# The last group of attention tiles in two parts, and a signal of its own for the first token tile of the last step

## The chip, the cores and the metric

One core of a Trainium2 chip (trn2) runs the whole program. The metric is the device time of one execution in microseconds; what is quoted is the median of several runs. A profile of one execution stands beside it. All data is fp32; fp32r is the format in which TensorE takes an fp32 operand in one pass, and the kernel splits operands into a high and a low part to keep precision.

## The reference

Three stages, each fed by the one before.

```python
# attention: B, H, S, D = 2, 8, 768, 64, 16 clusters per head
q_assign = argmax(q_n @ c_n.T); k_assign = argmax(k_n @ c_n.T)    # normalised rows
scores = scale * q @ k.T, set to -1e9 where q_assign != k_assign
attn = softmax(scores) @ v
x = attn as 1536 tokens of 8 * 64 = 512 features
# mixture of experts: E = 8, F = 1024, one expert per token
logits = (x / |x|) @ emb_n.T / tau
e = argmax(logits); gate = softmax(logits)[e]
x = gate * (relu(x @ w1[e]) @ w2[e])
# layer: d_ff = 2048
h = x @ w_in
g = (a0 + a1 h + a2 h^2 + a3 h^3) / (1 + |b0||h| + |b1| h^2 + 1e-6)
out = g @ w_out
```

## The kernel before

The program gives each engine its own instruction stream, and semaphores set the order between them. Where a line says `wait_ge(name, n)`, that engine stops there until the count is reached, and all that stands behind it in its stream waits too.

**Attention** goes head by head through 16 heads (two batches of eight), each with 768 queries as six tiles of 128. A tile's scores (`scores`, L350) go to two PSUM banks that alternate (banks 0 and 1, banks 2 and 3), VectorE takes the row maximum, ScalarE the exponential (`PR`), TensorE transposes it in two halves, ScalarE copies the transposed weights as the high part (`PTH`, L651) and VectorE subtracts for the low part (`PTL`, L1040). Three tiles make a group (`GT` = 3), so a head has two groups and the whole has `GROUPS` = 32. A group ends with four steps, all in PSUM bank 7 (`obank`): `values` on TensorE (L364, twelve matmuls of 384 columns: six key tiles, high and low), `store` on ScalarE (L635, a copy to `OS`), `back` on TensorE (L380, three products with `EB`, which turns the result to one row per token and adds the token's products with the expert vectors), and `normalise` on VectorE (L984, a multiply by the reciprocal row sums into `XO`). For all groups but the last one these steps are woven into the tiles of the next. The last group stands alone after the last tile (L468 to L470, L699, L1092 to L1093). `values` waits for the low parts of all three tiles and for `xo_done` of the group before, since both use bank 7.

**The router** then runs on VectorE with three helps from ScalarE and one from TensorE (L1098 on): the logits of the last head are added, the largest chosen (`choices`), the squares of the last head's features (`SQ`, computed by ScalarE at L706 after it has loaded the table for square roots at L700) are summed, the tokens get their positions in a list sorted by expert, and GpSimd scatters the 1536 rows to HBM in twelve indirect DMAs (L892). `xo_done` at `GROUPS` also lets SyncE ask for the weights of expert 1 (L260).

**The experts** run over chunks of 256 sorted tokens: load, scale, transpose, first product, second product.

**The layer** takes 6 chunks (`NCH`) of 256 tokens. Each chunk has eight steps (`PAIRS`), one for each 256 hidden features: `first_product`, the rational function on ScalarE, VectorE and GpSimd, and three steps later (`LAG`) `second_product` (L544), which adds to bank 6 for the first tile of 128 tokens (six matmuls) and to bank 7 for the second (six more) and signals `g4_done` once, after both. At the end of a chunk `results` copies bank 6 on ScalarE (L762) and bank 7 on VectorE (L1206), VectorE also copies the two columns of token numbers for the chunk (`tok_now`), and GpSimd writes the rows to `out` with an indirect DMA for each token tile (`send`, L904), the first after `o_act`, the second after `o_dve`, both after `idx_done`.

Of the kernel before, what the change touches and what calls it, by code (L numbers as in the profile page):

```python
# [6 lines left out]
ALU = mybir.AluOpType  # L7
ACT = mybir.ActivationFunctionType
AX = mybir.AxisListType

P = 128
B, H, S, D = 2, 8, 768, 64
C = 16
HEADS = B * H
HP = HEADS // 2
JT = S // P
# [7 lines left out]
NCH = TOK // CH  # L24
PAIRS = FF // CH
HW = D + E
GCOL, TCOL = H * HW, H * HW + 1
XW = H * HW + 2
GT = 3
HG = JT // GT  # L30
GROUPS = HEADS * HG
# [21 lines left out]
def program(nc, q, k, v, cent, emb, tau, w1, w2, w_in, w_out, coef_a, coef_b, cst, tokid, out, dbg=None):  # L53
# [4 lines left out]
    with ExitStack() as ctx:  # L58
# [3 lines left out]
        def sem(name):  # L62
            return ctx.enter_context(nc.semaphore(name))
# [35 lines left out]
        XO = esb("XO", [P, NT, XW])  # L99
# [9 lines left out]
        EB = esb("EB", [P, H, HW])  # L109
# [3 lines left out]
        VS = [esb(f"VS{i}", [P, JT, 2, D], F32R) for i in range(2)]  # L113
# [5 lines left out]
        PTH = [esb(f"PTH{i}", [P, JT, GT * P], F32R) for i in range(2)]  # L119
        PTL = [esb(f"PTL{i}", [P, JT, GT * P], F32R) for i in range(2)]  # L120
        OS = esb("OS", [P, GT * P])
        NM = esb("NM", [P, 2, JT])
        SM = esb("SM", [P, 2, JT])
        RS = esb("RS", [P, GT])
# [29 lines left out]
        OUT = sb("OUT", [P, 2, DM])  # L154
# [5 lines left out]
        PS = ctx.enter_context(nc.psum_tensor("PS", [P, 8, 512], F32))  # L160
# [6 lines left out]
        prep_pe, s_done, pt_done, pv_done, back_done = (sem(n) for n in ("prep_pe", "s_done", "pt_done", "pv_done", "back_done"))  # L167
        qkt_done, op_done, vs_done = (sem(n) for n in ("qkt_done", "op_done", "vs_done"))
        arg_step, onehot_done, oh_done, oht_done, pool_ready = (sem(n) for n in ("arg_step", "onehot_done", "oh_done", "oht_done", "pool_ready"))
        max_done, exp_done, pth_done, ptl_done = (sem(n) for n in ("max_done", "exp_done", "pth_done", "ptl_done"))  # L170
        os_done, rs_done, xo_done = sem("os_done"), sem("rs_done"), sem("xo_done")
        raw_in = [[sem(f"raw_in{n}_{i}") for i in range(4)] for n in range(2)]
        w_high, w_high_act, w_low = sem("w_high"), sem("w_high_act"), sem("w_low")
        tau_in, xs_scaled = sem("tau_in"), sem("xs_scaled")
# [4 lines left out]
        yh_done, yl_done, g3_done, g4_done = (sem(n) for n in ("yh_done", "yl_done", "g3_done", "g4_done"))  # L179
        ah_done, u_done, t_done, root_done, r0_done = (sem(n) for n in ("ah_done", "u_done", "t_done", "root_done", "r0_done"))  # L180
        q_done, v_done, w_done, n_done, r_done, gg_done = (sem(n) for n in ("q_done", "v_done", "w_done", "n_done", "r_done", "gg_done"))
        gh_done, gl_done, o_act, o_dve, idx_done = (sem(n) for n in ("gh_done", "gl_done", "o_act", "o_dve", "idx_done"))

        def features(rows):
# [136 lines left out]
        def _(pe):  # L321
# [42 lines left out]
            def values(g, par, grp, part):  # L364

                y = HG * g + grp
                if part == 0:
                    pe.wait_ge(ptl_done, 2 * GT * (y + 1))
                    pe.wait_ge(vs_done, 2 * g + 2)
                    if needed(y):  # L370

                        pe.wait_ge(xo_done, y)
                for kt in range(3 * part, 3 * part + 3):
                    vs = VS[par][:, kt, :, :].rearrange("p a d -> p (a d)")
                    nc.tensor.matmul(obank[:, 0:GT * P], vs, PTH[grp][:, kt, :], start=(kt == 0), stop=False)  # L375
                    last = nc.tensor.matmul(obank[:, 0:GT * P], vs, PTL[grp][:, kt, :], start=False, stop=(kt == JT - 1))  # L376
                if part:
                    last.then_inc(pv_done, 1)

            def back(g, grp):  # L380

                pe.wait_ge(os_done, HG * g + grp + 1)
                for t in range(GT):
                    last = nc.tensor.matmul(obank[:, t * HW:(t + 1) * HW], OS[:, t * P:(t + 1) * P],  # L384
                                            EB[:, bass.ds(g % H, 1), :].rearrange("p a w -> p (a w)"), start=True, stop=True)
                last.then_inc(back_done, 1)
# [78 lines left out]
            with pe.Fori(1, HP - 1) as pr:  # L465
                steps(2 * pr)
            steps(HEADS - 2, end=True)
            for part in range(2):  # L468
                values(HEADS - 1, 1, 1, part)
            back(HEADS - 1, 1)  # L470
            if dbg is not None:
                return

# [70 lines left out]
            def second_product(c, j, start):  # L544
                s = PAIRS * c + j
                pe.wait_ge(gl_done, s + 1)
                if start:
                    pe.wait_ge(w_low, 8 * (E + 1) + j + 1)
                for t in range(2):
                    if j == 0 and needed(c):  # L550

                        pe.wait_ge((o_act, o_dve)[t], c)
                    for f in range(2):
                        g = 2 * (j % 4) + f
                        tok = slice(t * P, (t + 1) * P)
                        m = slice(f * DM, (f + 1) * DM)
                        last = cut_products(PS[:, 6 + t, :], HH[:, g, tok], HL[:, g, tok], HIGH[1][:, j, m], LOW[1][:, j, m],
                                            j == 0 and f == 0, j == PAIRS - 1 and f == 1)
                last.then_inc(g4_done, 1)

            def first_products():
# [28 lines left out]
        def _(act):  # L590
# [44 lines left out]
            def store(g, grp):  # L635
                act.wait_ge(pv_done, HG * g + grp + 1)
                nc.scalar.activation(OS[:, :], obank[:, 0:GT * P], ACT.Copy).then_inc(os_done, 1)
# [58 lines left out]
            with act.Fori(1, HP - 1) as pr:  # L696
                steps(2 * pr)
            steps(HEADS - 2, end=True)
            store(HEADS - 1, 1)  # L699
            nc.scalar.activation(warm[:, :], ident[:, 0:1], ACT.Sqrt)  # L700
            if dbg is not None:
                return


            act.wait_ge(xo_done, GROUPS)
            nc.scalar.activation(SQ[:, :, :], XO[:, JT:NT, (H - 1) * HW:(H - 1) * HW + D], ACT.Square).then_inc(r_act, 1)  # L706
            act.wait_ge(r_dve, SUMMED)
# [52 lines left out]
                                     ACT.Copy).then_inc(gh_done, 1)  # L760

            def results(c):  # L762
                act.wait_ge(g4_done, 8 * c + 8)

                act.wait_ge(rows_sent, 16 * NT + 32 * c)
                nc.scalar.activation(OUT[:, 0, :], PS[:, 6, :], ACT.Copy).then_inc(o_act, 1)
# [155 lines left out]
        def _(dve):  # L922
# [61 lines left out]
            def normalise(g, grp):  # L984
                y = HG * g + grp
                dve.wait_ge(rs_done, 2 * y + 2)
                dve.wait_ge(back_done, y + 1)
                nc.vector.tensor_tensor(XO[:, bass.ds(JT * (g // H) + GT * grp, GT), bass.ds(HW * (g % H), HW)],
                                        obank[:, 0:GT * HW].rearrange("p (j d) -> p j d", d=HW),
                                        RS[:, :].unsqueeze(2).to_broadcast([P, GT, HW]), ALU.mult).then_inc(xo_done, 1)  # L990
# [99 lines left out]
            normalise(HEADS - 1, 0)  # L1090
            dve.wait_ge(xo_done, GROUPS - 1)
            inverse_sums(HEADS - 1, 1, 1)  # L1092
            normalise(HEADS - 1, 1)  # L1093
            if dbg is not None:
                return


            dve.wait_ge(xo_done, GROUPS)  # L1098
            dve.wait_ge(numbers_in, 48)
            last_head = slice((H - 1) * HW + D, H * HW)  # L1100
# [103 lines left out]
                                        ALU.subtract).then_inc(yl_done, 1)  # L1204

            def results(c):  # L1206
                dve.wait_ge(g4_done, 8 * c + 8)

                dve.wait_ge(rows_sent, 16 * NT + 32 * c)
                nc.vector.tensor_copy(OUT[:, 1, :], PS[:, 7, :]).then_inc(o_dve, 1)  # L1210
                dve.wait_ge(tok_in, 16)
                nc.vector.tensor_copy(tok_now[:, :], tok_sorted[:, bass.ds(2 * c, 2)]).then_inc(idx_done, 1)

            def layer_chunk(c, cpar, start=False, end=False):
                for j in range(PAIRS):
# [63 lines left out]
```

## Time and profile before

| | |
|---|---|
| median of 3 runs | 811.92 us (809.16 to 816.36) |
| the profiled execution | 810.35 us |
| its span, first to last instruction | 808.5 us |
| TensorE busy (matmuls) | 744.6 us, 92% |
| VectorE busy | 608.6 us, 75% |
| ScalarE busy | 466.9 us, 58% |
| GpSimd busy | 348.1 us, 43% |
| mean granted TensorE clock | 0.968 |

In the rows, PE is TensorE and PEld its weight loads, DVE is VectorE, ACT is ScalarE, POOL is GpSimd, SP is SyncE. A row of the timeline gives the start, the duration, the engine, the line and the operation; where neighbours are merged, "x6" tells how many, and the duration is from the first start to the last end. A matmul's duration holds its way through the array, so successive ones overlap; their starts tell the pace. A bracket tells how long the engine had been idle and what ended that.

### The profile page before, as it was taken

To read this page: it belongs to the slowest core of one execution; us is meant where nothing else is said; L and a number is where in the kernel's file an instruction comes from. 1 tells how busy PE (TensorE), PEld (TensorE's weight loads), DVE (VectorE), ACT (ScalarE), POOL (GpSimd) and SP (SyncE) were. 2 spreads that over 40 slices of the span, in tenths; PEclk is the share of its full clock that TensorE was granted. 3 is DMA by queue.
4 is the path that set the end of the run, shared out by engine and by line. 5 is a ranking of instruction groups with operands and counts; after the bars stand their busy time and mean duration, and the time that the engine had idled before them with its cause. 6 is when DMAs were issued, how large, how long until landed. Compare 5 with 4: busy or idle time off the path is not lost.

```text
span 808.5 us, 15460 instructions
## 1 busy us (share of the span) xinstructions
PE 744.6 (92%) x5289; PEld 694.3 (86%) x5290; DVE 608.6 (75%) x977; ACT 466.9 (58%) x884; POOL 348.1 (43%) x330
## 2 busy tenths in 40 slices
PE   7999999999999830899999999989999999999996
PEld 4899999999998720899999999979989999999995
DVE  5789888998888861456676666799987877777773
ACT  5677787787778840221222211467776767777672
POOL 3767667675665018014454344542232222222232
PEclk9899999999999975799999999999999999999999
DMA  9311111111210056134466544730000000000000
GB/s 268 88 31 35 35 46 32 29 39 29 49 39 1 1 174 239 60 124 173 179 237 237 202 160 171 252 106 1 0 28 1 27 1 1 26 0 26 0 26 27
DMA packets 67907, 64.66 MB, mean 80 GB/s; under 512 B 30872, under 2 KB 53528, under 8 KB 67872
## 3 DMA queue, kind: packets, MB, share of 16 engines
q1 hardware_dynamic: 65024, 57.29, 22.1%
q0 software_dynamic: 1920, 6.70, 2.1%
q8 instruction: 19, 0.31, 0.2%
q10 hardware_dynamic: 928, 0.23, 0.1%
q14 instruction: 16, 0.13, 0.0%
HBM read 56.92 MB, written 7.29 MB: 79 GB/s over the span
## 4 chain that ended last, share of the span: by engine, by line
PE 47%; issue 24%; DVE 15%; POOL 9%; ACT 2%; DMA 1%; POOLq 0%; DVEq 0%; SPq 0%; ACTq 0%
PE PS L489 8%; PE PS L490 8%; PE PS L491 8%; PE PS L401 6%; POOL HL L901 6%; DVE NM L953 3%; PE PS L360 3%; PE PS L361 3%; PE PS L375 2%; PE PS L376 2%; PE PS L342 2%; DVE PTL L1040 2%; POOL xs_dram L892 2%; POOL out L910 1%; PE PS L384 1%
## 5 line engine op out<-in xcount | busy, mean ns | idle before, releaser
L489 PE MATMUL PS<-XH,w_high 128*128 128x256 f32 x640 | 183.0, 286 | 5.6 <-DVE XL L1163 2.5
L490 PE MATMUL PS<-XL,w_high 128*128 128x256 f32 x640 | 182.6, 285 | 0.0
L491 PE MATMUL PS<-XH,w_low 128*128 128x256 f32 x640 | 182.6, 285 | 0.0
L825 POOL TENSOR_SCALAR w_high<-w_raw 128x1024 fp32r<-128x1024 f32 x76 | 95.3, 1273 | 134.0 <-DMA w_raw<-in_moe_w 108.7
L901 POOL TENSOR_TENSOR HL<-U,HH 128x512 fp32r<-128x512 f32 x48 | 62.5, 1303 | 186.5 <-ACT HH L759 186.5
L489 PEld LDWEIGHTS PS<-XH,w_high 128*128 128x128 f32 x640 | 124.1, 194 | 8.5 <-issue 4.9
L490 PEld LDWEIGHTS PS<-XL,w_high 128*128 128x128 f32 x640 | 124.2, 194 | 1.7
L491 PEld LDWEIGHTS PS<-XH,w_low 128*128 128x128 f32 x640 | 124.1, 194 | 0.0
L1040 DVE TENSOR_TENSOR PTL<-PS,PTH 128x384 fp32r<-128x384 f32 x192 | 98.1, 551 | 31.0 <-ACT PTH L651 30.7
L1024 DVE TENSOR_TENSOR w_low<-w_raw,w_high 128x1024 fp32r<-128x1024 f32 x80 | 112.0, 1429 | 9.3 <-issue 9.2
L651 ACT ACTIVATE PTH<-PS 128x384 fp32r<-128x384 f32 x192 | 84.8, 489 | 47.2 <-PE PS L401 46.7
L953 DVE TENSOR_REDUCE NM<-PS 128x1 f32<-128x768 f32 x96 | 90.9, 947 | 1.5 <-PE PS L361 1.5
L401 PE MATMUL PS<-consts,PR 128*128 128x128 f32 x576 | 83.7, 281 | 6.4 <-ACT PR L624 4.7
L624 ACT ACTIVATE PR<-PS,NM 128x768 f32<-128x768 f32 x96 | 86.9, 905 | 1.9 <-DVE NM L953 1.9
L734 ACT ACTIVATE HH<-PS 128x512 fp32r<-128x512 f32 x32 | 19.2, 599 | 109.3 <-PE PS L491 109.3
L489 PE MATMUL PS<-w_high,HH 128*128 128x512 f32 x192 | 75.7, 394 | 4.7 <-POOL HL L901 3.1
L401 PEld LDWEIGHTS PS<-consts,PR 128*128 128x128 f32 x576 | 66.9, 145 | 15.1 <-ACT PR L624 6.3
L490 PE MATMUL PS<-w_low,HH 128*128 128x512 f32 x192 | 75.3, 392 | 0.0
L491 PE MATMUL PS<-w_high,HL 128*128 128x512 f32 x192 | 74.8, 390 | 0.0
L360 PE MATMUL PS<-B,A 128*128 128x512 f32 x192 | 73.8, 384 | 0.9 <-POOL A L866 0.9
L489 PE MATMUL PS<-HH,w_high 128*128 128x256 f32 x256 | 73.2, 286 | 0.0
L490 PE MATMUL PS<-HL,w_high 128*128 128x256 f32 x256 | 72.5, 283 | 0.0
(174 smaller groups left out, 1699.0 us busy)
## 6 DMA issues: line engine op xcount, KB each, us to landing
w_raw<-in_moe_w SPq DMA_DIRECT2D x64, 512.0 KB, 8.1
xs<-xs_dram SPq DMA_DIRECT2D x9, 578.0 KB, 7.3
w_raw<-in_moe_w_in SPq DMA_DIRECT2D x8, 512.0 KB, 7.6
w_raw<-in_moe_w_out SPq DMA_DIRECT2D x8, 512.0 KB, 5.9
QK<-in_q SPq DMA_DIRECT2D x16, 192.0 KB, 3.0
V<-in_v SPq DMA_DIRECT2D x16, 192.0 KB, 2.4
QK<-in_k SPq DMA_DIRECT2D x15, 192.0 KB, 3.2
xs_dram<-zeros SPq DMA_DIRECT2D x1, 578.0 KB, 3.5
```

The lines of the kernel that those rows point to most:

```text
L360: nc.tensor.matmul(o[:, lo:hi], A1[par][:, cols], B1[par][:, lo:hi], start=True, stop=False)
L401: last = nc.tensor.transpose(pt_bank[hf][:, j * P:(j + 1) * P], PR[i % 2][:, c:c + P], ident)
L489: nc.tensor.matmul(o, wh, xh, start=first, stop=False)
L490: nc.tensor.matmul(o, wh, xl, start=False, stop=False)
L491: return nc.tensor.matmul(o, wl, xh, start=False, stop=last)
L624: nc.scalar.activation(PR[i % 2][:, :], s_bank(i % 2), ACT.Exp, bias=NM[:, par, i:i + 1], accum_out=SM[:, par, i:i + 1]).then_inc(exp_done, 1)
L651: nc.scalar.activation(PTH[grp][:, 3 * hf:3 * hf + 3, at:at + P], pt_bank[hf].rearrange("p (a q) -> p a q", a=3), ACT.Copy).then_inc(pth_d ...
L825: return nc.gpsimd.tensor_scalar(HIGH[par][:, p, :], RAW[par][:, p, :], 1.0, 0.0, ALU.mult, ALU.add)
L901: nc.gpsimd.tensor_tensor(HL[:, g:g + 2, :].rearrange("p a t -> p (a t)"), U[j % 2][:, :], HH[:, g:g + 2, :].rearrange("p a t -> p (a t)") ...
L953: nc.vector.tensor_reduce(NM[:, par, i:i + 1], s_bank(i % 2), AX.X, ALU.max, negate=True).then_inc(max_done, 1)
L1024: nc.vector.tensor_tensor(LOW[par][:, p, :], RAW[par][:, p, :], HIGH[par][:, p, :].bitcast(F32), ALU.subtract).then_inc(w_low, 1)
L1040: nc.vector.tensor_tensor(PTL[i // GT][:, 3 * hf:3 * hf + 3, at:at + P], pt_bank[hf].rearrange("p (a q) -> p a q", a=3), PTH[i // GT][:, 3 ...
```

## The change

It has two parts.

**The last group.** The last three query tiles of the last head no longer go through `values`, `store`, `back` and `normalise` as one group in bank 7. Tiles 0 and 1 of the group go first: twelve matmuls of 256 columns into bank 0, a copy of 256 columns, two products into bank 2, a multiply of 144 columns. Tile 2 follows: twelve matmuls of 128 columns into bank 1, a copy, one product into bank 3, a multiply of 72 columns. The matmuls of the first part wait only for the low parts of their two tiles. TensorE's order is matmuls of part 0, of part 1, product of part 0, of part 1. The first multiply signals a new semaphore, `last_part`, the second `xo_done`; the router's readers wait for both.

**The last step.** In the last chunk's last step `second_product` signals `left_done` after the six matmuls of the first token tile, and ScalarE's `results` waits for that alone. VectorE's `results` copies the token numbers ahead of the output tile in all chunks; in the last chunk it does so without waiting for the matmuls.

```diff
-            for part in range(2):
-                values(HEADS - 1, 1, 1, part)
-            back(HEADS - 1, 1)
+
+            def last_values(n, t0, t1):
+
+                pe.wait_ge(ptl_done, 2 * (GROUPS * GT - GT + t1))
+                for kt in range(JT):
+                    vs = VS[1][:, kt, :, :].rearrange("p a d -> p (a d)")
+                    nc.tensor.matmul(PS[:, n, 0:(t1 - t0) * P], vs, PTH[1][:, kt, t0 * P:t1 * P], start=(kt == 0), stop=False)
+                    last = nc.tensor.matmul(PS[:, n, 0:(t1 - t0) * P], vs, PTL[1][:, kt, t0 * P:t1 * P], start=False, stop=(kt == JT - 1))
+                last.then_inc(pv_done, 1)
+
+            def last_back(n, t0, t1):
+
+                pe.wait_ge(os_done, GROUPS + n)
+                for t in range(t0, t1):
+                    last = nc.tensor.matmul(PS[:, 2 + n, (t - t0) * HW:(t - t0 + 1) * HW], OS[:, t * P:(t + 1) * P], EB[:, H - 1, :],
+                                            start=True, stop=True)
+                last.then_inc(back_done, 1)
+            last_values(0, 0, GT - 1)
+            last_values(1, GT - 1, GT)
+            last_back(0, 0, GT - 1)
+            last_back(1, GT - 1, GT)
@@ second_product
+                    if isinstance(c, int) and c == NCH - 1 and j == PAIRS - 1 and t == 0:
+                        last.then_inc(left_done, 1)
                 last.then_inc(g4_done, 1)
@@ ScalarE
-            store(HEADS - 1, 1)
+            for n, t0, t1 in ((0, 0, GT - 1), (1, GT - 1, GT)):
+
+                act.wait_ge(pv_done, GROUPS + n)
+                nc.scalar.activation(OS[:, t0 * P:t1 * P], PS[:, n, 0:(t1 - t0) * P], ACT.Copy).then_inc(os_done, 1)
             nc.scalar.activation(warm[:, :], ident[:, 0:1], ACT.Sqrt)
+            act.wait_ge(last_part, 1)
             act.wait_ge(xo_done, GROUPS)
@@ results on ScalarE
-                act.wait_ge(g4_done, 8 * c + 8)
+                if isinstance(c, int) and c == NCH - 1:
+                    act.wait_ge(left_done, 1)
+                else:
+                    act.wait_ge(g4_done, 8 * c + 8)
@@ VectorE
-            normalise(HEADS - 1, 1)
+            dve.wait_ge(rs_done, 2 * GROUPS)
+            for n, t0, t1 in ((0, 0, GT - 1), (1, GT - 1, GT)):
+                dve.wait_ge(back_done, GROUPS + n)
+                nc.vector.tensor_tensor(XO[:, JT + GT + t0:JT + GT + t1, (H - 1) * HW:H * HW],
+                                        PS[:, 2 + n, 0:(t1 - t0) * HW].rearrange("p (j d) -> p j d", d=HW),
+                                        RS[:, t0:t1].unsqueeze(2).to_broadcast([P, t1 - t0, HW]), ALU.mult).then_inc((last_part, xo_done)[n], 1)
+            dve.wait_ge(last_part, 1)
             dve.wait_ge(xo_done, GROUPS)
@@ results on VectorE
-                dve.wait_ge(g4_done, 8 * c + 8)
+                if not isinstance(c, int) or c < NCH - 1:
+                    dve.wait_ge(g4_done, 8 * c + 8)
                 dve.wait_ge(rows_sent, 16 * NT + 32 * c)
-                nc.vector.tensor_copy(OUT[:, 1, :], PS[:, 7, :]).then_inc(o_dve, 1)
                 dve.wait_ge(tok_in, 16)
                 nc.vector.tensor_copy(tok_now[:, :], tok_sorted[:, bass.ds(2 * c, 2)]).then_inc(idx_done, 1)
+                if isinstance(c, int) and c == NCH - 1:
+                    dve.wait_ge(g4_done, 8 * c + 8)
+                nc.vector.tensor_copy(OUT[:, 1, :], PS[:, 7, :]).then_inc(o_dve, 1)
```

## Rows read from the trace of the kernel before

**Rows 1.** The page: TensorE's busy time, share and instructions; the chain that ended last.

```profile
PE 744.6 (92%) x5289; PEld 694.3 (86%) x5290; DVE 608.6 (75%) x977; ACT 466.9 (58%) x884; POOL 348.1 (43%) x330
...
PE 47%; issue 24%; DVE 15%; POOL 9%; ACT 2%; DMA 1%; POOLq 0%; DVEq 0%; SPq 0%; ACTq 0%
```

**Rows 2.** Timeline, 285 to 292.5 us, all engines: the end of attention.

```profile
285.51 0.79 PE L384 MATMUL PS<-EB,OS 128*128 128x72 f32 x6
...
286.16 1.02 DVE L1040 TENSOR_TENSOR PTL<-PS,PTH 128x384 fp32r<-128x384 f32 x2 [0.68 <-ACT PTH L651]
...
287.10 0.37 DVE L988 TENSOR_TENSOR XO<-PS,RS 128x216 f32<-128x216 f32 x1
...
287.62 0.41 PE L375 MATMUL PS<-PTH,VS 128*128 128x384 f32 x1 [1.32 <-DVE XO L988]
...
289.61 0.34 PE L376 MATMUL PS<-PTL,VS 128*128 128x384 f32 x1
289.98 0.49 ACT L637 ACTIVATE OS<-PS 128x384 f32<-128x384 f32 x1 [2.98 <-PE PS L376]
290.49 1.28 ACT L700 ACT_TABLE_LOAD   x1
...
290.53 0.89 PE L384 MATMUL PS<-EB,OS 128*128 128x72 f32 x6 [0.58 <-ACT OS L637]
291.52 0.38 DVE L988 TENSOR_TENSOR XO<-PS,RS 128x216 f32<-128x216 f32 x1 [3.63 <-PE PS L384]
291.79 0.20 ACT L700 ACTIVATE warm<-consts 128x1 f32<-128x1 f32 x1
...
291.94 0.52 ACT L706 ACTIVATE SQ<-XO 128x384 f32<-128x384 f32 x1
291.94 0.21 DVE L1101 TENSOR_TENSOR LG<-LG,XO 128x48 f32<-128x48 f32 x1
```

**Rows 3.** Timeline, 292 to 300 us: the sum over squares, the first row scatter.

```profile
293.64 0.55 DVE L1110 TENSOR_REDUCE t<-SQ 128x6 f32<-128x384 f32 x1
...
299.52 1.15 POOL L892 DMA_INDIRECT xs_dram<-XO,pos_i  x1 [34.31 <-DVE XO L1139]
```

**Rows 4.** Timeline, 798 to 808.5 us: the last step and the last writes.

```profile
798.62 0.50 PE L489 MATMUL PS<-w_high,HH 128*128 128x512 f32 x1 [0.24 <-POOL HL L901]
...
799.88 0.39 PE L491 MATMUL PS<-w_high,HL 128*128 128x512 f32 x1
...
801.25 0.39 PE L491 MATMUL PS<-w_high,HL 128*128 128x512 f32 x1
801.67 0.60 ACT L766 ACTIVATE OUT<-PS 128x512 f32<-128x512 f32 x1 [4.48 <-PE PS L491]
801.67 0.69 DVE L1210 COPY OUT<-PS 128x512 f32<-128x512 f32 x1 [5.14 <-PE PS L491]
802.28 0.16 DVE L1212 COPY tok_now<-tok_sorted 128x2 int32<-128x2 int32 x1
803.24 0.98 POOL L910 DMA_INDIRECT out<-OUT,tok_now  x1 [4.68 <-DVE tok_now L1212]
804.53 0.96 POOL L910 DMA_INDIRECT out<-OUT,tok_now  x1 [0.30 <-issue]
```

**Rows 5.** Two stretches: length, busy by engine with counts, granted clock, DMA share, GB/s.

```profile
328.00:334.00 6.00, 5.92 (x27) 5.93 (x28) 1.23 (x1) 0.40 (x1) 0.00 (x0) 0.50 0.01 3
334.00:340.00 6.00, 6.00 (x51) 6.00 (x51) 3.64 (x4) 2.32 (x5) 0.00 (x0) 0.98 0.04 3
```

**Rows 6.** Narrow matmuls: six transposes in the timeline; the group by form.

```profile
277.01 0.82 PE L401 MATMUL PS<-consts,PR 128*128 128x128 f32 x6
...
L401 PE MATMUL PS<-consts,PR 128*128 128x128 f32 x576 | 83.7, 281 | 6.4 <-ACT PR L624 4.7 <-DVE PTL L1040 0.2
```

**Rows 7.** Timeline at the first chunk boundary of the layer, VectorE and TensorE.

```profile
586.89 0.68 DVE L1210 COPY OUT<-PS 128x512 f32<-128x512 f32 x1
...
589.07 0.40 PE L489 MATMUL PS<-w_high,HH 128*128 128x512 f32 x1
```

More of the change, by code:

```diff
@@ L170, in program @@
         max_done, exp_done, pth_done, ptl_done = (sem(n) for n in ("max_done", "exp_done", "pth_done", "ptl_done"))
-        os_done, rs_done, xo_done = sem("os_done"), sem("rs_done"), sem("xo_done")
+        os_done, rs_done, xo_done, last_part = sem("os_done"), sem("rs_done"), sem("xo_done"), sem("last_part")
         raw_in = [[sem(f"raw_in{n}_{i}") for i in range(4)] for n in range(2)]
@@ L181, in program @@
         q_done, v_done, w_done, n_done, r_done, gg_done = (sem(n) for n in ("q_done", "v_done", "w_done", "n_done", "r_done", "gg_done"))
+        left_done = sem("left_done")
         gh_done, gl_done, o_act, o_dve, idx_done = (sem(n) for n in ("gh_done", "gl_done", "o_act", "o_dve", "idx_done"))
```

## The prediction

> **What bounds the kernel now.** I read the page first: in [rows 1] TensorE is busy for 92% of the span, and the chain that ended last gives it 47%, with VectorE's 15% and GpSimd's 9% of single-file work beside it. So most of the kernel is a stream of matmuls, and outside that stream are a few places where one engine after another waits for a small result. The change touches two of them, which I then read in the timeline, instruction by instruction.
>
> The first is the end of attention [rows 2]. Reading down: the back-projection of tiles 0 to 2 of the last head is issued up to 286.0 us, VectorE ends the last low halves (PTL) at 286.16 + 1.02 = 287.18 and the normalisation of tiles 0 to 2 at 287.10 + 0.37 = 287.47. Only then does TensorE start the twelve matmuls of the last group (287.62), because they use the bank that this normalisation reads. They end at 289.61 + 0.34 = 289.95; ScalarE copies them (289.98 to 290.47), TensorE projects back (290.53 to 291.42), VectorE normalises (291.52 to 291.90), and the router starts at 291.94. So 1.3 us of TensorE lies idle before the group, and then 4.3 us go to four steps in single file.
>
> Behind it stands the router. VectorE runs it nearly without a pause: it takes the first sum over the squares at 293.64, and GpSimd issues the scatter of rows at 299.52 [rows 3]. Nothing in that stretch has an absolute time of its own: the scatter, the load of sorted rows, the transposes and the first expert each wait for the one before, and expert 1's weights are asked for by the same semaphore. A microsecond taken off before 291.94 therefore travels to the end.
>
> The second place is the end of the last chunk [rows 4]. The last step of the second product starts at 798.62; its first six matmuls are for the first token tile, the next six for the second. The sixth starts at 799.88 and the twelfth at 801.25 and ends at 801.64. Both engines wait for the twelfth and copy together from 801.67. ScalarE's copy ends at 802.27, VectorE's at 802.36, the token numbers at 802.44; GpSimd's first output scatter starts at 803.24, the second at 804.53, and the span ends at 808.5, 3.97 us after that.
>
> **Part one, the last group in two parts.** Removed: the wait for normalisation 0 and for tile 5's PTL ahead of tiles 3 and 4. Added: twelve more weight loads and matmuls, one more ScalarE copy, one more VectorE multiply.
> - Tiles 3 and 4: VectorE works in order, so tile 4's PTL lies before 286.16. TensorE can go on one spacing behind the back-projection, at about 286.15. A 256-column matmul takes its place every 6.00 / 51 = 0.118 us (second stretch of [rows 5]), so the twelfth starts at 287.45 and, lasting the 0.28 us of a matmul of short width [rows 6], ends at 287.73.
> - ScalarE's copy of 256 columns lies between 0.49 (384 columns) and the 0.20 of one column, both in [rows 2]; I take 0.39. It runs from 287.76 to 288.15, hidden by part two's matmuls.
> - Tile 5: PTL is there at 287.18, so TensorE doesn't stop: from 287.57, twelve matmuls of 128 columns. The trace has no such matmul with these operands (fp32r). The lower bound is the spacing of six 128-column transposes, (0.82 - 0.28) / 5 = 0.108 us [rows 6]. The upper is the spacing of 512 columns, (801.25 - 799.88) / 6 = 0.228 us [rows 4]. The 256-column spacing of 0.118 lies near the lower one, and fewer columns should not cost more, so I take 0.11: the last starts at 288.78 and ends at 289.06.
> - ScalarE copies 128 columns in about 0.29: 289.09 to 289.38. TensorE meanwhile does the first back-projection (four instructions of the kind whose six take 0.89 in [rows 2]): 288.9 to 289.5. The second (two instructions) runs from 289.44 to 289.83.
> - VectorE multiplies 144 columns (0.31, between 0.37 for 216 and the 0.20 of [rows 2] that is nearly all fixed) from 289.6 to 289.91, then 72 columns (0.24) from 289.94 to 290.18.
> The router's start moves from 291.90 to 290.18: **1.7 us**. With the first row's bounds: 0.108 gives 1.7; 0.228 adds 12 x 0.118 = 1.4 and leaves 0.3.
>
> What is late next is ScalarE. Its table load (1.28) and warm-up (0.20) follow its last copy [rows 2]: 289.4 to 290.9, past 290.18. The squares (0.52) then run from 290.9 to 291.4 instead of at once. VectorE asks for them 1.70 us after its start [rows 2, 3], at 291.9, so 0.5 us of cover is left and the cost is zero. The load has 1.28 us in this trace. The Trainium skill (ScalarE: Activation LUTs, What ACT_TABLE_LOAD costs) adds a drain of about 1.38 us for a switch, 2.66 in all; before the load in this trace there are 0.02 us. An estimate by the page would have the squares end at 292.8 and leave a gain of 0.8 rather than 1.7; the trace speaks against it.
>
> **Part two, the last step.** ScalarE now waits for the sixth matmul, which ends one 0.39 us matmul after 799.88, at 800.27 [rows 4]. Copy: 800.30 to 800.90. The token numbers are copied before, where VectorE had 5.14 us of idle time [rows 4], so they cost nothing there. GpSimd started 0.80 us after the last thing that it waited for (802.44 to 803.24); so now 800.90 + 0.80 = 801.70. The second scatter follows 804.53 - 803.24 = 1.29 later, at 802.99. It needs VectorE's copy, still at 802.36, which is there while GpSimd writes the first. Gain 804.53 - 802.99 = **1.5 us**. If GpSimd is quicker to wake, the second copy becomes the bound: 802.36 + 0.80 = 803.16, gain 1.4. If the two waits cost 0.2 more, 1.3.
>
> In all other chunks VectorE copies the token numbers ahead of the output, so the bank of the second token tile comes free 0.16 us later. At the first boundary it came free at 587.57, and the matmul that needs it starts at 589.07 [rows 7]: hidden by 1.5 us. Without that cover it would be 5 x 0.16 = 0.8 us. The new semaphore waits and increments are a few hundredths.
>
> **Sum.** 1.7 + 1.5 = 3.2 us. The profiled span of 808.5 becomes 805.3, and its execution of 810.35 becomes 807.15. That execution lies 1.6 under the median of the runs, 811.92; against this median the forecast is **811.92 - 3.2 = 808.7 us**, 0.4% less.
>
> **The rivals.**
> 1. *Narrow matmuls are dear.* The twelve of 128 columns take 0.228 each; the first part gives 0.3, the sum is 1.8: 810.1 us. For it: no row with these operands at that width. Against it: 256 columns already run at 0.118, near the load's own pace. The Trainium skill (FP8 and Floating Point Precision, TensorE Precision Notes) has true fp32 take four passes; an estimate from that for 128 columns at 2.4 GHz is 0.21 us. The trace shows one pass at 256 columns and can't show 128. Chance 0.15.
> 2. *The clock takes half of part one back.* TensorE's granted clock is 0.50 (1.2 GHz) from 328 to 334 us though it is 99% busy, and 0.98 from 334 to 340 [rows 5]: 27 matmuls in the first stretch against 51. If the rise stays where it is while the work starts 1.7 us earlier, 1.7 us more lie at half speed and 0.85 goes back: 809.6 us. If it comes sooner after the start than now, it gives back up to half of the 6 us, 3.0; I count with less than half of that, 1.2: 807.5. No row says which. Chance 0.12.
> 3. *Only the last step gains*, because the earlier router start meets something that doesn't move. Price: 1.7, time 810.4. Against it: every wait behind 291.94 that I followed is on its predecessor. Chance 0.08.
> 4. *Slower than before: the clock stays low in the first expert.* Each microsecond of dense work at half clock costs half of one, so all of 3.2 us is gone when the low stretch is 6.4 us longer, over 12.4 us from the work's start; at 14 us it would be 812.7. For it: TensorE still rests some 30 us ahead. Against it: 6 us is what this same rest led to. Chance 0.03.
>
> **How the numbers follow.** The forecast has 0.62; the rest goes to the rivals. The costs' bounds give 1.2 to 4.4 us less (0.3 or 2.0 from part one, 1.3 or 1.6 from part two, the clock giving 1.2 or taking 0.85 in a few cases), which is 807.5 to 810.7. The runs shown lie 7.2 us apart (809.16 to 816.36), so a median of three adds some 2 us on either side: the range is 805.0 to 812.2. A change of 1% (8 us) is about what a measurement of this kernel tells from none. Faster by that would need two and a half times my sum: 0.04. Slower by that would need rival 4 with over 20 us of low clock: 0.02. Within 1%: 0.94.
>
> **What would show it.** Right: the first VectorE instruction of the router about 1.7 us earlier, twelve narrow matmuls at 0.11, a squares instruction behind the table load with no VectorE idle before the sum over them, the scatter some 8 us after the router's start as now; at the end ScalarE's copy 1.4 us ahead of VectorE's and 0.8 us from its end to the first scatter. Wrong: narrow matmuls 0.2 apart (rival 1); the same start of the first expert, with other lengths until the clock rises (2, 4); an idle scatter or load of rows (3). The forecast falls if the experts and the layer, some 470 us of dense matmuls that the diff leaves alone, don't keep their length.

## The result

| | before | changed |
|---|---|---|
| median of 22 runs | 813.40 us (809.16 to 816.36) | 809.18 us (806.51 to 812.69) |
| ratio | | 0.9952, 95% interval 0.9939 to 0.9964 |
| span of the profiled execution | 808.5 us | 804.6 us |

The kernel is faster by 0.5%, between 2.9 and 5.0 us by the interval; 808.7 us and 3.2 us less were forecast.

The profile after is read at the same places as before. First the end of attention, the timeline of the changed kernel from 285.7 to 292.8 us:

```profile
285.74 0.79 PE L385 MATMUL PS<-EB,OS 128*128 128x72 f32 x6
...
286.32 0.37 PE L475 MATMUL PS<-PTH,VS 128*128 128x256 f32 x1
286.39 1.02 DVE L1068 TENSOR_TENSOR PTL<-PS,PTH 128x384 fp32r<-128x384 f32 x2 [0.68 <-ACT PTH L672]
...
287.33 0.37 DVE L1016 TENSOR_TENSOR XO<-PS,RS 128x216 f32<-128x216 f32 x1
...
287.71 0.28 PE L476 MATMUL PS<-PTL,VS 128*128 128x256 f32 x1
...
287.83 0.22 PE L475 MATMUL PS<-PTH,VS 128*128 128x128 f32 x1
...
288.03 0.38 ACT L723 ACTIVATE OS<-PS 128x256 f32<-128x256 f32 x1 [0.80 <-PE PS L476]
...
289.01 0.28 PE L476 MATMUL PS<-PTL,VS 128*128 128x128 f32 x1
289.13 0.97 PE L483 MATMUL PS<-EB,OS 128*128 128x72 f32 x6
289.33 0.28 ACT L723 ACTIVATE OS<-PS 128x128 f32<-128x128 f32 x1 [0.91 <-PE PS L476]
289.62 1.28 ACT L724 ACT_TABLE_LOAD   x1
289.84 0.52 DVE L1124 TENSOR_TENSOR XO<-PS,RS 128x144 f32<-128x144 f32 x2 [1.73 <-PE PS L483]
...
290.46 0.21 DVE L1135 TENSOR_TENSOR LG<-LG,XO 128x48 f32<-128x48 f32 x1
...
291.02 0.51 ACT L731 ACTIVATE SQ<-XO 128x384 f32<-128x384 f32 x1
...
292.16 0.55 DVE L1144 TENSOR_REDUCE t<-SQ 128x6 f32<-128x384 f32 x1
```

The first row answers to the first of [rows 2] and lies 0.23 us later, so distances from it are what to compare. The router's first instruction (L1135) follows at 4.72 us, where it was 6.43: 1.71 us gained. The pause of TensorE ahead of the last group is gone: the next matmul (L475) comes 0.58 us after the back-projection began and not 2.11. The squares now start 0.56 us after the router, behind the table load, and are ready at 291.53, when VectorE asks for them at 292.16. So this new neighbour costs nothing, with 0.6 us left.

Then the last step, the timeline from 796.1 us to the end:

```profile
796.11 0.50 PE L508 MATMUL PS<-w_high,HH 128*128 128x512 f32 x1 [0.25 <-POOL HL L929]
...
797.37 0.39 PE L510 MATMUL PS<-w_high,HL 128*128 128x512 f32 x1
...
797.80 0.60 ACT L794 ACTIVATE OUT<-PS 128x512 f32<-128x512 f32 x1 [3.12 <-PE PS L510]
...
798.74 0.39 PE L510 MATMUL PS<-w_high,HL 128*128 128x512 f32 x1
799.16 0.69 DVE L1249 COPY OUT<-PS 128x512 f32<-128x512 f32 x1 [5.06 <-PE PS L510]
799.17 0.98 POOL L938 DMA_INDIRECT out<-OUT,tok_now  x1 [3.11 <-ACT OUT L794]
800.62 0.96 POOL L938 DMA_INDIRECT out<-OUT,tok_now  x1 [0.47 <-issue]
```

ScalarE copies while the second tile's matmuls run, 1.36 us ahead of VectorE; in [rows 4] both began together. From the first row to the end of the span are 8.49 us, and were 9.88: 1.39 gained. The two scatters stand 1.45 us apart instead of 1.29.

That is 3.10 us in the two places of the change. The two profiled executions differ by 3.9. The rest is in the experts and the layer: from the first expert's first matmul to the last step it takes 469.48 us and not 470.54. These are two stretches of the changed kernel, the columns as in [rows 5]:

```profile
326.60:331.00 4.40, 4.37 (x20) 4.37 (x21) 1.23 (x1) 0.00 (x0) 0.00 (x0) 0.50 0.02 4
331.00:335.40 4.40, 4.40 (x39) 4.40 (x38) 2.00 (x3) 1.41 (x3) 0.00 (x0) 1.00 0.00 0
```

TensorE's work in the first expert began at 326.63 and its clock rose from 1.2 to 2.4 GHz 4.4 us later. In the kernel before it began at 328.08, and the rise came 6.2 us later. That is 1.8 us less at half speed. By the starts of the same matmuls it gave 0.8 of the 1.06: TensorE was 1.45 us earlier than in the kernel before at the expert's first matmul, and 2.22 us earlier once both ran at 2.4 GHz. The other 0.27 stands at the end of the experts, where one subtraction of VectorE lasts 1.59 us and not 1.85.

The trace of the changed kernel also has a stretch at 1.2 GHz that the trace before does not have, at the start of the layer:

```profile
539.20:542.60 3.40, 3.40 (x10) 2.62 (x9) 3.33 (x6) 1.95 (x4) 0.44 (x1) 0.50 0.02 5
```

It costs TensorE 1.43 us: at the first `second_product` of the layer (540.75 before, 538.26 now) TensorE is 2.49 us earlier than before, at that product's last matmul 1.06. But the total does not see it. At the first chunk boundary of the layer the kernel before had a pause, which takes the delay up:

```profile
587.61 0.47 PE L489 MATMUL PS<-w_high,HH 128*128 128x512 f32 x1 [1.61 <-ACT OUT L766]
```

```profile
585.12 0.47 PE L508 MATMUL PS<-w_high,HH 128*128 128x512 f32 x1
```

TensorE, now without a pause there, is 2.49 us earlier again. From the layer's first `second_product` to the last step it takes 257.87 us before and 257.85 now.

The sum over the whole span: the front 0.23 later, the last group 1.71, the stretch to the first expert 0.03 longer, experts and layer 1.06, the last step 1.39; together 3.9.

### The profile page after: what moved, and what is told of

Read it like the earlier page. It is cut to its first block, busy times and chain, and to the rows that moved or that the text cites. A ratio compares the mean times of both kernels' runs of the same rounds, so it can differ in the third digit from the quotient of the medians.

```text
span 804.6 us, 15490 instructions
## 1 busy us (share of the span) xinstructions
PE 745.5 (93%) x5301; PEld 695.0 (86%) x5302; DVE 607.0 (75%) x978; ACT 467.2 (58%) x885; POOL 348.8 (43%) x330
## 4 chain that ended last, share of the span: by engine, by line
PE 47%; issue 24%; DVE 15%; POOL 9%; ACT 2%; DMA 1%; POOLq 0%; DVEq 0%; SPq 0%; ACTq 0%
PE PS L508 8%; PE PS L509 8%; PE PS L510 8%; PE PS L402 6%; POOL HL L929 6%; DVE NM L981 3%; PE PS L361 3%; PE PS L362 3%; PE PS L343 2%; PE PS L376 2%; PE PS L377 2%; POOL xs_dram L920 2%; DVE PTL L1068 2%; PE PS L335 1%; PE PS L385 1%
## 5 line engine op out<-in xcount | busy, mean ns | idle before, releaser
L1052 DVE TENSOR_TENSOR w_low<-w_raw,w_high 128x1024 fp32r<-128x1024 f32 x80 | 110.2, 1407 | 9.2 <-issue 9.2
```

The costliest lines, as they stand in the source:

```text
L1052: nc.vector.tensor_tensor(LOW[par][:, p, :], RAW[par][:, p, :], HIGH[par][:, p, :].bitcast(F32), ALU.subtract).then_inc(w_low, 1)
```

## The experiments

All kernels of the study carry one more difference: the bounds of an expert's chunks, which are loaded from memory, are checked against their range on each engine's sequencer.

```diff
-            return [nc.values_load(table[0:1, r, bass.ds(e, 1)], engines=[eng.engine], min_val=bottom[r], max_val=top[r],
-                                   skip_runtime_bounds_check_because=WHY) for r in rows]
+            return [nc.values_load(table[0:1, r, bass.ds(e, 1)], engines=[eng.engine], min_val=bottom[r], max_val=top[r]) for r in rows]
```

So they are compared with each other, by their ratios to the kernel before measured on the same chip, and by distances in their traces.

**The base.** The kernel before with this difference alone.

> The kernel before, with one difference that all kernels of this study carry: the loads of an expert's bounds are followed by a check of their range on the engine's own sequencer. It is the base for the others. Both theories expect the same of it: the two places of the change keep their lengths (from the last back-projection of tiles 0 to 2 to the router's first instruction 6.4 us; from the last step's first matmul to the span's end 9.9 us), and the experts' part costs up to 5 us more.

Measured: 815.87 us (12 runs), ratio to the kernel before 1.0045 (1.0024 to 1.0066). In its trace the distance to the router is 6.47 us (291.63 to 298.10), from the last step to the end it is 9.95. The checks cost about 3.7 us (2.0 to 5.4). The waits of TensorE from 330 to 800 us show them: "issue", time in which it waited for nothing that the profile shows, is 5.1 us there.

```profile
PE PS L488 <- issue: 5.1, 3, 1.7
```

In the changed kernel without the checks the same row has 1.5 us, as in the kernel before:

```profile
PE PS L508 <- issue: 1.5, 3, 0.5
```

**The changed kernel with the checks**, twice, on two occasions.

> The changed kernel with the same range checks. Theory (the two gains are local and add up, 1.7 and 1.4, and what the profiled pair showed beyond them, some 0.8, is a stretch of low TensorE clock of another length): over many runs it is 3.1 us faster than the base. Rival (the earlier start shortens the low stretch each time): 3.9 or more.

> The changed kernel with the range checks once more, on the same chip as the next two, which start from it. Both theories: 3.1 us faster than the base of this study, so within 0.2% of the kernel before, and in the trace the same two distances as in the first run of it (4.7 us to the router, 8.5 us from the last step to the end).

Measured: 812.59 us, ratio 0.9996 (0.9977 to 1.0014), and 811.05 us, ratio 0.9977 (0.9960 to 0.9993). Against the base's ratio these are 0.49% and 0.68% less, 4.0 and 5.5 us, with intervals of some 2.3 us on either side; by the medians of the first occasion it is 3.3. The traces are sharper: 4.73 us to the router both times, 8.50 us from the last step to the end both times. These distances repeat within 0.05 us. What lies between them does not: from the first expert's first matmul to the last step it is 473.5 us in the base's trace, and 476.8 and 474.1 in these two, so the spans of single traces can't test a gain of 3 us. The totals don't reject 3.1 us by the first occasion and lie above it by the second; they can't choose between 3.1 and 3.9.

**Each part alone.**

> Only the last group in two parts; the last step as before. Theory: 1.7 us faster than the base, and in the trace 4.7 us from the last back-projection of tiles 0 to 2 to the router's first instruction. Rival (the clock adds to an earlier start): 2.5 us faster.

> Only the last step: its signal after the first token tile and the token numbers ahead of the output. Theory: 1.4 us faster than the base, all of it between the last step's first matmul and the span's end (8.5 us instead of 9.9); the experts' first low stretch of the clock has no reason to differ. Rival (the order of VectorE's two copies in the other chunks costs): up to 0.8 less.

Measured: part one alone 813.41 us, ratio 1.0011 (0.9994 to 1.0028), which is 0.34% or 2.8 us under the base; 4.72 us to the router, 9.92 from the last step to the end. Part two alone 813.77 us, ratio 1.0015 (0.9995 to 1.0034), 0.30% or 2.4 us under the base; 6.46 us to the router, 8.58 us from the last step to the end. In the traces each part moves its own distance and leaves the other's as it was, so they add. The totals are both above the theory's 1.7 and 1.4. They have some 2.3 us on either side, which holds the theory and the rival alike, so they can't choose.

**Which half of part one does it?** The change gives the last group banks of its own, and it splits the group. One kernel has only the banks, one only the split; both have the last step as before. These two, and the next two, were executed once, so only distances in their traces are read. Of the first, TensorE's part is shown; ScalarE and VectorE follow it with one copy and one multiply.

```diff
 # e3: banks 0 and 2, one group of three tiles
-            last_values(0, 0, GT - 1)
-            last_values(1, GT - 1, GT)
-            last_back(0, 0, GT - 1)
-            last_back(1, GT - 1, GT)
+            last_values(0, 0, GT)
+            last_back(0, 0, GT)
 # e4: two parts, but the old wait
                 pe.wait_ge(ptl_done, 2 * (GROUPS * GT - GT + t1))
+                pe.wait_ge(xo_done, GROUPS - 1)
```

> The last group in one piece, as before, but in banks 0 and 2 of its own, so that it no longer waits for the normalisation of the group before; the last step as before. Both theories are read from the first back-projection of tiles 0 to 2 to the router's first instruction: 6.43 us in the kernel before, 4.72 in the changed one. Theory (bank and split gain only together): the group still waits for tile 5's low parts, which end 0.29 us before that normalisation, so 6.1 us. Rival (the free bank is most of the gain): under 5.6 us.

> The last group in two parts in banks of their own, but the matmuls of each part wait for the normalisation of the group before as they did before the change; the last step as before. Same stretch. Theory: the first part starts 2.11 us after the back-projection instead of 0.58, everything behind it follows at the changed kernel's distance of 4.14 us, so 6.25 us, near the 6.43 of before: the split alone gives 0.2. Rival (the split is most of the gain, by shorter copies and products): under 5.6 us.

Measured: 6.09 us with the banks alone and 6.23 us with the split alone (291.22 to 297.45 in its trace). Against the 6.47 us of the base, which has the same checks, these are gains of 0.38 and 0.24 us, where both together give 1.74. Two lines of the kernel with the banks alone, from the timeline, show why:

```profile
286.66 1.02 DVE L1058 TENSOR_TENSOR PTL<-PS,PTH 128x384 fp32r<-128x384 f32 x2 [0.69 <-ACT PTH L666]
...
287.74 0.45 PE L473 MATMUL PS<-PTH,VS 128*128 128x384 f32 x1 [0.94 <-DVE PTL L1058]
```

The bank is free, but the undivided group still waits for the low parts of its youngest tile, 0.06 us behind their end. And in the kernel with the split alone the bracket of the first matmul of the last group names the old wait:

```profile
293.33 0.36 PE L474 MATMUL PS<-PTH,VS 128*128 128x256 f32 x1 [1.32 <-DVE XO L1010]
```

It starts 2.11 us after the back-projection began, as in the base (2.12), so the 0.24 us of the split alone are no wait at all: they come from the shorter steps behind that matmul, 4.12 us up to the router and not 4.35. There were two waits that end 0.3 us apart: the banks alone take one away and uncover the other, the split alone takes away only the one that ends first. Both rivals fall.

**What holds the second scatter?** The changed last step has 1.45 us between the scatters where the prediction had 1.29. Either VectorE's copy now binds, or GpSimd does something longer. One kernel shortens that copy to half of the columns, the other puts three copies to a scratch tile ahead of it.

```diff
 # e6
-                nc.vector.tensor_copy(OUT[:, 1, :], PS[:, 7, :]).then_inc(o_dve, 1)
+                cols = DM // 2 if isinstance(c, int) and c == NCH - 1 else DM
+                nc.vector.tensor_copy(OUT[:, 1, 0:cols], PS[:, 7, 0:cols]).then_inc(o_dve, 1)
 # e7
+                if isinstance(c, int) and c == NCH - 1:
+                    for n in range(1, 4):
+                        nc.vector.tensor_copy(U[0][:, 0:256], PS[:, 7, 0:256]).then_inc(left_done, 1)
+                        dve.wait_ge(left_done, 1 + n)
                 nc.vector.tensor_copy(OUT[:, 1, :], PS[:, 7, :]).then_inc(o_dve, 1)
```

> The changed kernel, but VectorE copies only half of the 512 columns of the last chunk's second token tile (the other half of these rows is left out). Read from the last step's first matmul to the end, 8.49 us in the changed kernel, and between the two last scatters, 1.45 us. Theory (the second scatter waits for VectorE's copy and starts 0.77 us after its end): the copy ends 0.3 us sooner, then the first scatter's own length binds, the distance is 1.29 us and the stretch 8.33. Rival (the 1.45 us lies in GpSimd): both stay.

> The changed kernel, but VectorE makes three copies of 256 columns to a scratch tile, one after another, before it copies the last chunk's second token tile. Theory: that copy ends about 1.2 us later, the second scatter starts 0.77 us after its end, and the span ends 1.2 us later. Rival (GpSimd sets the distance): the delay shows only above the first 0.3 us, and the start lies nearer than 0.77 us to the copy's end.

The end of the timeline with the short copy, then with the late copy:

```profile
808.71 0.43 DVE L1249 COPY OUT<-PS 128x256 f32<-128x256 f32 x1 [5.06 <-PE PS L509]
808.71 0.98 POOL L937 DMA_INDIRECT out<-OUT,tok_now  x1 [3.11 <-ACT OUT L793]
810.00 0.96 POOL L937 DMA_INDIRECT out<-OUT,tok_now  x1 [0.30 <-issue]
```

```profile
804.45 0.98 POOL L937 DMA_INDIRECT out<-OUT,tok_now  x1 [3.11 <-ACT OUT L793]
805.83 0.69 DVE L1252 COPY OUT<-PS 128x512 f32<-128x512 f32 x1
807.28 0.96 POOL L937 DMA_INDIRECT out<-OUT,tok_now  x1 [1.85 <-issue]
```

With the short copy the distance is 1.29 us and the last step to the end 8.35 us (8.33 expected). With the late copy the scatter starts at 807.28, 0.76 us after the copy's end at 806.52, and the last step to the end is 9.91 us. That is 1.42 more than in the changed kernel, where 1.2 was expected; the copy itself comes 1.39 later. So the second scatter starts at the later of two moments: 1.29 us after the first, or 0.77 us after VectorE's copy. The rival falls.

**The clock.** The profiled pair owed 0.8 us to TensorE's clock in the first expert. Three kernels keep TensorE busy while it would wait for the scattered rows, with matmuls whose result nobody reads (`idle` is the kernel's own helper for that, L433 in the kernel before).

```diff
 # e5 (e8: idle(8) behind transposes(0) as well)
+            pe.wait_ge(r_act, SQUARES)
+            idle(130)
             pe.wait_ge(table_done, 1)
             pe.drain().then_inc(tx_done, 1)
             transposes(0)
 # e9
+            pe.wait_ge(r_act, SQUARES)
+            idle(40)
             pe.wait_ge(table_done, 1)
             pe.drain().then_inc(tx_done, 1)
+            idle(88)
             transposes(0)
+            idle(8)
```

> The changed kernel, but TensorE runs 130 matmuls whose result nobody reads (bf16, 512 columns, bank 7) after the two small products of the router, while it would wait some 30 us for the scattered rows. Theory (the first expert's first 4 to 6 us run at 1.2 GHz because TensorE has rested, which costs half of that, and the eight transposes 1 us): 3 to 4 us faster than the changed kernel, granted clock 1.0 from 320 us on, the first expert's matmuls 0.12 us apart from the start. Rival (a pause of 2.5 us behind the transposes lets the clock fall again, or the extra matmuls delay the scatter): 1 us or less. This bears on the question of the prediction, how far the clock's low stretch moves the total.

> As the one before, with eight more such matmuls between the transposes and the first expert's first product. Theory (the clock holds over a pause of 2.5 us): the same time within 0.5 us. Rival (it falls there): 2 to 3 us faster than the one before.

Measured: 813.98 us, ratio 1.0009 (0.9986 to 1.0032) for the first, 811.31 us, ratio 0.9978 (0.9959 to 0.9998) for the second, on the chip where the changed kernel had 811.05. Neither is faster, so the theory of 3 to 4 us fell. The second is 2.5 us faster than the first, with as much on either side, where its theory ("the clock holds over the pause") expected the same time; the trace below decides against that theory. Two causes show in the first kernel's trace. ScalarE's first scaling of rows was late:

```profile
325.17 1.34 ACT L742 ACTIVATE xg<-xs 128x512 f32<-128x512 f32 x2 [27.12 <-PEq L526]
```

Its idle time ended with TensorE's drain (L526), which I had put behind all 130 matmuls; in the changed kernel it ends with the rows' transfer. From scatter to first expert were 29.4 us and not 28.6; in the second kernel too. And the clock fell behind the pause that follows the transposes, as the next work began. Four stretches of the first kernel: transposes, pause, first expert, the rest:

```profile
326.50:327.70 1.20, 1.09 (x8) 0.86 (x8) 0.00 (x0) 0.02 (x2) 0.00 (x0) 1.00 0.00 0
...
329.00:330.30 1.30, 0.00 (x0) 0.00 (x0) 0.97 (x1) 0.00 (x0) 0.00 (x0) 1.00 0.57 221
330.30:333.80 3.50, 3.49 (x16) 3.49 (x17) 1.23 (x1) 0.00 (x0) 0.00 (x0) 0.51 0.02 5
333.80:336.00 2.20, 2.20 (x21) 2.20 (x20) 0.39 (x1) 0.60 (x1) 0.00 (x0) 1.00 0.00 0
```

In the second kernel the first expert ran at 2.4 GHz from its start. The third kernel moves the drain ahead of most of the matmuls and fills the pause.

> The same extra matmuls, 40 ahead of TensorE's drain that lets ScalarE scale the first rows, 88 behind it and 8 in the later pause, so that the drain comes at about 304 us as it may and not at 325. Theory (the two kernels before lost 1.5 us because ScalarE waited for that drain, 27 us of idle that ended with TensorE's instruction and not with the rows' transfer): scatter to first expert 27.6 us instead of 28.6 in the changed kernel (transposes at 2.4 GHz), the first expert at 2.4 GHz from the start, in all 3 us faster than the changed kernel with range checks. Rival (the low stretch of the first expert costs little in the total, since the start of the layer waits for VectorE's and GpSimd's work): 1 us faster at most.

Measured: 808.24 us (806.07 to 813.29, 12 runs), ratio to the kernel before 0.9944 (0.9924 to 0.9963). Against the changed kernel with the same checks (0.9996 and 0.9977) that is 0.5% and 0.3% less, 4.2 and 2.7 us, each with some 2.2 us on either side. The rows' transfer releases ScalarE again, and the first expert runs at 2.4 GHz from its start:

```profile
321.37 1.34 ACT L744 ACTIVATE xg<-xs 128x512 f32<-128x512 f32 x2 [25.97 <-DMA xs<-xs_dram]
```

```profile
322.70:326.50 3.80, 2.82 (x16) 1.61 (x16) 1.23 (x1) 1.03 (x2) 0.69 (x1) 1.00 0.51 158
326.50:331.00 4.50, 4.45 (x37) 4.46 (x38) 1.87 (x3) 0.60 (x1) 0.00 (x0) 1.00 0.02 4
```

The rival (1 us at most) lies outside the interval of the first comparison and just inside that of the second. The traces speak against it too: from the first expert's first matmul to the layer's first `second_product` it takes 213.3 us here, and 218.9 and 216.2 in the two traces of the changed kernel with checks. Part of that is not the first expert: those traces have two stretches and one of 3.4 us at half speed further on in the experts, this one has none, and whether the extra matmuls have to do with it is open. One term was missed: scatter to first expert took 28.3 us, and not 27.6, since the transposes waited 0.54 us for ScalarE and the eight matmuls behind them did not end the wait for the split operands. This kernel is faster than the kernel before although it carries the checks. Without them, which wasn't run, it would by an estimate from these differences lie some 3 us under the changed kernel.

## Why the prediction was right

By its own steps, with the times of the trace after moved back by the 0.23 us of the later front:

| step | forecast | trace |
|---|---|---|
| first matmul of tiles 3 and 4 | 286.15 | 286.09 |
| its twelfth | 287.45 | 287.48 |
| copy of 256 columns | 0.39 | 0.38 |
| twelfth matmul of 128 columns | 288.78 | 288.78 |
| copy of 128 columns, start and length | 289.09, 0.29 | 289.10, 0.28 |
| first multiply | 289.6 | 289.61 |
| gain at the router | 1.7 | 1.71 |
| squares ready ahead of the demand | 0.5 | 0.6 |

The decision among unknown costs that carried it was the spacing of 128-column matmuls. It is (289.01 - 287.83) / 11 = 0.107 us, the 0.108 of the transposes in [rows 6], so rival 1 (0.228 each) is wrong. The table load of ScalarE starts at 289.62, where the copy ends at 289.61, and lasts 1.28 us. The Trainium skill (FP8 and Floating Point Precision, TensorE Precision Notes) gives true fp32 four passes; that describes these fp32r operands at 128 columns no more than at 256. The Trainium skill (ScalarE: Activation LUTs, What ACT_TABLE_LOAD costs) adds a drain of about 1.38 us to the load; the trace after does not show it either.

In the last step ScalarE's copy and the first scatter came where they were forecast (1.69 and 3.06 us after the step's first matmul, 1.68 and 3.08 forecast). The second scatter was put 1.29 us after the first, and came at 1.45. The working named the right bound, VectorE's copy plus 0.80, and put it aside for the case that GpSimd is quicker to wake; the slip was to say that the copy "is there while GpSimd writes the first" and so is free, although the 0.80 runs from the copy's end whatever GpSimd does meanwhile. The term was 1.5 and measured 1.39. Nothing hidden came out: at the first boundary of the layer VectorE's output copy ends at 585.23, and the matmul that needs its bank starts at 586.59; and the layer kept its length to 0.02 us, as said above.

The sum was 3.2; the two places give 3.10. The runs say 3.9, interval 2.9 to 5.0. In the profiled pair 0.8 of the surplus is the clock of the first expert, by the second branch of rival 2: the rise came sooner after the start of the work, by 1.8 us. Is that the change's doing? In the traces with the changed kernel's front the stretch from the first expert's start to the rise is 4.4, 4.4, 3.3, 4.5, 3.5 and 4.3 us. It is 6.2 in the kernel before, 4.9 in the base, 4.4 with part two alone, 3.1 with the banks alone, 5.4 with the split alone. It differs by 1.0 us between two executions of one kernel, and the two groups overlap; an effect of the change is neither shown nor excluded. Nor do the granted clocks of all executions decide it: the changed kernel has on average 53 us at 1.2 GHz (22 executions), the kernel before 55 (80 executions), and this difference of 2 us has a standard error of 1.2. So the sum is right, and whether the surplus in the medians (0.8 us) is more than noise stays open.

That the forecast of 808.7 us came within 0.5 us of the measured median is in part luck: it was taken off 811.92, the median of three runs, which lies 1.5 us under the 813.40 of 22, and the medians differ by 1.0 us more than the sum. The bounds ahead of the range don't come out of their own terms: 0.3 + 1.3 - 0.85 is 0.75 and 2.0 + 1.6 + 1.2 is 4.8, where 1.2 and 4.4 were written, and the 2.0 has no row. The result lies inside by either.

Rival 3 is wrong: the scatter followed the router's start at 7.57 to 7.59 us in every trace, and the first expert followed it at 28.5 to 28.8 us in every kernel that left TensorE idle there. Rival 4 is wrong: in no trace did the clock take more than 6.2 us from the first expert's start to rise, where it asked for over 12.4.

## What to carry to other kernels

When two waits end close together, removing the later one is worth about their distance, and removing the earlier one nothing; here they end 0.3 us apart, the two halves of part one gave 0.38 and 0.24 us alone and 1.74 together. Read for each the row of what would end last next. A small serial gain is best tested by the distance between two rows on either side of it, which repeated within 0.05 us while medians of 12 runs moved by 1.5. And ask of a wait that is put down as hidden whether its latency starts when the producer ends or when the consumer is free.

## What the runs showed of the hardware

- **An indirect DMA on GpSimd** of 128 rows starts 0.77 us after the end of the instruction on another engine that it waits for (0.80 before, 0.77 in the changed kernel for both scatters, 0.76 with the late copy), though GpSimd is free, or 0.30 us after the one ahead of it when its waits are met.
- **The granted clock goes with much of the scatter between executions.** In 22 executions of the changed kernel the mean clock lay between 0.962 and 0.971. Spans at 0.962 were 810.0 to 810.8 us, at 0.971 they were 806.3 to 806.8. Twice what the mean clock lacks to 1, times the span, gives the time at 1.2 GHz (62 us and 47 us). Over all 22 a microsecond more of it went with 0.3 us more span. The traces show where it differs: two traces of the changed kernel with checks have two stretches and one of 3.4 us at half speed at the starts of later experts, and the one more cost TensorE 1.5 us (from 381.6 us on).
- **A pause does not decide alone whether the clock falls.** Behind a pause of 2.66 us it fell as the next work started (330.3 us above), which then ran for 3.5 us at half speed; where the extra matmuls left only pauses of 0.54 and 0.97 us, it held. But in the kernel before it held behind a pause of 2.85 us (540.75), where the changed kernel's fell 0.95 us into the work behind one of 2.58 us (538.26). And in one trace of the changed kernel with checks it fell behind a pause of 1.72 us (432.5) and held behind one of 1.68 (483.8).
